# Odd pairs' scores in the other half of the partitions and in a second bank

### What does this kernel compute?

```python
for t in range(S):
    kt, vt, bt = (k_n[:, :, t], v[:, :, t], beta[:, :, t, None])
    y[:, :, t] = np.einsum('bhd,bhde->bhe', q[:, :, t], state)
    v_old = np.einsum('bhde,bhd->bhe', state, kt)
    state = state + bt[:, :, :, None] * np.einsum('bhd,bhe->bhde', kt, vt - v_old)
...
for e in range(E):                       # soft experts, all tokens
    h = np.maximum(x @ w1[e], 0.0)
    out += p[:, e:e + 1] * (h @ w2[e])
...
expert_idx = np.argmax(logits, axis=1)   # hard experts, one for each token
```

### What does the change do?

The scores of an even pair go where they went, into the first of the half chunk's two banks. Those of an odd pair go to the second bank, and there to the half of the partitions on which their keys and queries lie. One call makes the scores of all 16 pairs of a half chunk and signals after the last even and after the last odd pair. The masked products of the odd pairs are read from one half of the partitions and written to the other.

```diff
+    ROWS_HELD = (ROWS_FAR, ROWS_T)
...
+    def score_bank(c, ch, odd):
+        return score_banks[min(c, 1)][2 * ch + odd]
...
         def masked(c, v):
+            ch, odd = divmod(v, 2)
...
-            scores = score_banks[min(c, 1)][v]
-            for hh2, rows in enumerate(ROWS_FAR):
-                last = nc.vector.tensor_tensor(QP[rows, hh2, eight_pairs(v)[2], :], scores[rows],
-                                               upper[rows].unsqueeze(1).to_broadcast([HALF, 8, HALF]), ALU.mult)
+            for hh2, held in enumerate(ROWS_HELD[odd]):
+                last = nc.vector.tensor_tensor(QP[ROWS_FAR[hh2], hh2, NPAIR * ch + odd:NPAIR * ch + NPAIR:2, :],
+                                               score_bank(c, ch, odd)[held],
+                                               upper[held].unsqueeze(1).to_broadcast([HALF, 8, HALF]), ALU.mult)
             last.then_inc(p_ok, 1)
...
-        def scores(c, v):
-            ch, a0, _ = eight_pairs(v)
-            if v == 0:
+        def scores(c, ch):
+            if ch == 0:
                 pe.wait_ge(q_in, 32 * (c + 1))
                 if c:
                     pe.wait_ge(yy_ok, NCH * (c + 1))
-            if v >= 2 and c:
-                pe.wait_ge(p_ok, VN * c + v - 1)
-            dst = score_banks[min(c, 1)][v]
-            for a in range(8):
+            elif c:
+                pe.wait_ge(p_ok, VN * c + 2)
+            for a in range(NPAIR):
                 for hh2 in range(2):
-                    k, q = kT[ROWS_D[hh2], c % 2, a0 + a, ch, :], QP[ROWS_D[hh2], hh2, NPAIR * ch + a0 + a, :]
-                    last = nc.tensor.matmul(dst[ROWS_FAR[hh2], a, :], k, q, start=True, stop=True)
-            last.then_inc(p_mm, 1)
+                    k, q = kT[ROWS_D[hh2], c % 2, a, ch, :], QP[ROWS_D[hh2], hh2, NPAIR * ch + a, :]
+                    held = ROWS_HELD[a % 2][hh2]
+                    last = nc.tensor.matmul(score_bank(c, ch, a % 2)[held, a // 2, :], k, q, start=True, stop=True)
+                if a >= NPAIR - 2:
+                    last.then_inc(p_mm, 1)
...
                 if a in (4, 5):
-                    scores(c, 2 * (a - 4))
-                    scores(c, 2 * (a - 4) + 1)
+                    scores(c, a - 4)
```

More of the change, by code:

```diff
@@ L1374, in tensor @@
             gram(1, v)
-        for v in range(VN):
-            scores(0, v)
+        for ch in range(NCH):
+            scores(0, ch)
         pe.wait_ge(gr_ok, VN)
```

### Where does the old version spend its time?

The page is one execution under the profiler, slowest core; times in us unless marked ns, Lnnn a source line. Parts: engine busy times, 40 slices in busy tenths (PEclk is TensorE's granted clock), DMA queues, the critical chain, the costliest instruction groups (busy, mean ns, idle before and its releaser), DMA issues.

```text
span 1315.1 us, 29540 instructions
## 1 busy us (share of the span) xinstructions
PE 1273.0 (97%) x12132; PEld 1069.1 (81%) x12132; DVE 709.9 (54%) x1150; ACT 513.6 (39%) x876; POOL 577.8 (44%) x623
## 2 busy tenths in 40 slices
PE   5899999999999999999999999999999999999997
PEld 5778888888888878888777887888888888888886
DVE  8756565558565465555646547522364364625442
ACT  2323433353423534235432344333443344635442
POOL 2366334944259343593426824344354243323322
PEclk7799999999999999999999999999999999999999
DMA  7056225544354332444334332335454315534411
GB/s 242 31 131 215 95 81 140 165 128 74 101 130 162 115 82 93 130 152 126 69 99 125 107 97 77 73 116 201 118 104 135 113 37 193 172 133 132 141 34 30
DMA packets 69313, 154.40 MB, mean 117 GB/s; under 512 B 12305, under 2 KB 28600, under 8 KB 67784
## 3 DMA queue, kind: packets, MB, share of 16 engines
q1 hardware_dynamic: 63976, 141.04, 36.5%
q0 software_dynamic: 4352, 10.45, 2.4%
q10 hardware_dynamic: 864, 1.18, 0.5%
HBM read 139.59 MB, written 11.28 MB: 115 GB/s over the span
## 4 chain that ended last, share of the span: by engine, by line
PE 88%; DMA 3%; DVE 1%; issue 1%; SPq 0%; ACT 0%; POOL 0%; POOLq 0%; DVEq 0%; ACTq 0%
PE bank L1329 11%; PE bank L1330 10%; PE bank L1331 10%; PE bank L1316 10%; PE bank L1317 10%; PE bank L1318 10%; PE bank L1651 7%; PE bank L1666 3%; PE bank L1667 3%; PE bank L1673 3%; PE bank L1284 2%; PE bank L1243 2%; PE bank L1659 2%; PE bank L1180 2%; PE bank L1267 1%
## 5 line engine op out<-in xcount | busy, mean ns | idle before, releaser
L472 POOL TENSOR_TENSOR wsl<-raw,wsh 128x768 fp32r<-128x768 f32 x133 | 245.1, 1843 | 429.8 <-ACT wsh L602 429.7
L875 DVE SCALAR_TENSOR_TENSOR hl<-bank,hh 128x512 fp32r<-128x512 f32 x192 | 132.6, 690 | 396.3 <-ACT hh L606 395.5
L606 ACT ACTIVATE hh<-bank 128x512 fp32r<-128x512 f32 x192 | 114.8, 598 | 557.3 <-PE bank L1318 557.3
L1329 PE MATMUL bank<-hh,wsh 128*128 128x512 f32 x576 | 236.1, 410 | 0.9 <-DVE tmp L905 0.9
L1330 PE MATMUL bank<-hh,wsl 128*128 128x512 f32 x576 | 225.9, 392 | 1.7 <-issue 1.7
L1316 PE MATMUL bank<-xhl,wsh 128*128 128x512 f32 x576 | 224.8, 390 | 1.7 <-DMA xhl<-xhl 0.9
L1331 PE MATMUL bank<-hl,wsh 128*128 128x512 f32 x576 | 226.0, 392 | 0.0
L1317 PE MATMUL bank<-xhl,wsh 128*128 128x512 f32 x576 | 224.4, 390 | 0.0
L1318 PE MATMUL bank<-xhl,wsl 128*128 128x512 f32 x576 | 224.3, 389 | 0.0
L602 ACT ACTIVATE wsh<-raw 128x768 fp32r<-128x768 f32 x192 | 160.6, 837 | 19.2 <-DMA raw<-in_w_soft 19.1
L1329 PEld LDWEIGHTS bank<-hh,wsh 128*128 128x128 f32 x576 | 108.5, 188 | 26.4 <-issue 1.3
(11 more groups left out here) (206 smaller groups left out, 2010.0 us busy)
## 6 DMA issues: line engine op xcount, KB each, us to landing
raw<-in_w_soft SPq DMA_DIRECT2D x192, 384.0 KB, 3.1
rawT<-in_w_top SPq DMA_DIRECT2D x64, 384.0 KB, 5.2
QP<-in_q SPq DMA_DIRECT2D x12, 512.0 KB, 7.2
pb<-p_scratch SPq DMA_DIRECT2D x24, 256.0 KB, 3.7
kT<-in_k SPq DMA_DIRECT2D x5, 1024.0 KB, 5.2
vN<-in_vn SPq DMA_DIRECT2D x6, 768.0 KB, 5.0
kN<-in_kn SPq DMA_DIRECT2D x6, 768.0 KB, 5.3
sq<-in_ks SPq DMA_DIRECT2D x5, 768.0 KB, 5.2
```

The lines of the kernel that those rows point to most:

```text
L472: nc.gpsimd.tensor_tensor(wsl[:, n % WB, :], raw[:, n % RB, :], f32(wsh[:, n % WB, :]), ALU.subtract).then_inc(wlp_ok, 1)
L606: nc.scalar.activation(hh[:, n % 2, :], ps_h[n % 2][:, :], ACT.Relu).then_inc(hi_ok, 1)
L875: nc.vector.scalar_tensor_tensor(out=hl[:, n % 2, :], in0=ps_h[n % 2][:, :], scalar=0.0, in1=f32(hh[:, n % 2, :]), op0=ALU.max, op1=ALU.su ...
L1329: nc.tensor.matmul(o, wsh[:, w, cols], hh[:, n % 2, :], start=(f == 0), stop=False)
```

### How fast was the old version?

| what | value |
|---|---|
| time, median of 3 runs | 1309.12 us (1308.31 to 1314.41) |
| the profiled execution | 1316.82 us, span 1315.1 us |
| PE (TensorE matmul) busy | 1273.0 us, 97% |
| PEld (weight load) busy | 1069.1 us, 81% |
| DVE (VectorE) busy | 709.9 us, 54% |
| ACT (ScalarE) / POOL (GpSimd) busy | 513.6 us, 39% / 577.8 us, 44% |
| granted TensorE clock, mean | 0.979 of full speed |
| score matmuls (L1180) | 768 records, 128 ahead of the soft experts, 640 in ten slices of 64 |
| mask products (L835) | 48, median 688 ns, 4 in a slice |

### What was predicted before the run?

TensorE was taken to bound the kernel, 88% of the last-ending chain being matmuls. From 1309.1 us, 4 us for ten score slices and 0.5 us for chunk 0's scores gave 1304.6 us, range 1300.0 to 1309.8 us.

### What happened to the run time?

New time over old: 0.993, so faster.

| | before | after |
|---|---|---|
| time, median | 1309.12 us (1307.09 to 1314.41, 5 runs) | 1301.13 us (1297.95 to 1301.64, 5 runs) |
| ratio after / before | | 0.993, 95% interval 0.9914 to 0.9947 |
| the profiled execution | 1316.82 us, span 1315.1 us | 1297.95 us, span 1296.2 us |
| PE busy | 1273.0 us | 1253.3 us |
| DVE / ACT / POOL busy | 709.9 / 513.6 / 577.8 us | 708.7 / 514.0 / 577.9 us |

The account below looks back on a forecast made before the run.

Parts of the forecast that it names:

- TensorE sets the end, so a slice counts in full: Score slices between the soft experts' products: TensorE time saved there counts almost in full, ten times, about 4 us.
- Four blocks of the array in turn: Score matmuls: rotating through four array blocks instead of alternating between two lowers 29 ns a record to 22 to 23.
- 0.4 us for a slice: Each 2.01 us slice of 64 score records was to shrink by about 0.4 us, 4 us over ten.
- 22 to 23 ns: Pace expected for scores on four blocks: above the scan's 19 ns, because scores have 64 moving columns, not 48.
- Full overlap: Score slices: if the four blocks overlap fully, 16 ns a record, gain 8 us, 1301 us; no chance of its own.
- the far case: Score slices on four fully overlapping blocks: 16 ns a record, gain 8 us, 1301 us; no chance of its own.
- faster by over 0.5%: Whole kernel: outcome more than 0.5% faster, chance 0.27, against 0.68 within 0.5% and 0.05 slower by over 0.5%.
- the small number: Whole kernel: about 0.4 us less a slice, 4 us over ten; within 0.5% had chance 0.68.
- Half a microsecond from the scores of the first chunk: Chunk 0's scores, at half clock: perhaps 2 us shorter, counted as 0.5 us because ScalarE and VectorE follow with own work.
- The masks and the reads across the halves: VectorE's four masks behind each slice: may start only at the slice's end, but nothing is lost.
- the way to a slower kernel: Reads across halves twice as long: masks 2.81 to 4.2 us, TensorE loses 0.5 us a slice, 1314 us; slower side 0.05.

### Why was the prediction right in its mechanism and too small in its size?

**TensorE sets the end, so a slice counts in full: right.** The slices of scores became shorter by 9.2 us in sum, and the median fell by 8.0 us (7 to 11 us by the interval). Nothing was hidden by another engine; with the two loops of the scores exchanged, so that only one quarter of the array works at a time, the slices took 13.3 us more in sum and the kernel 14.7 us more.

**Four blocks of the array in turn, lower or upper rows by lower or upper columns, instead of two, are what speeds the scores: right, and the main cause of the result.** With the odd pairs only moved to the second bank, and their results left in the old half, the kernel took 1312.14 us against 1311.64 us and the slice 2.01 us as before. With all four blocks, in either order, the slice takes 1.09 us. With one block at a time it takes 3.34 us. What paces such small matmuls is their own block. Each matmul stands in the trace as two records, and a block takes a record every 58 to 59 ns, with one, two or four blocks in turn: with one the starts are 58 or 59 ns apart, with two 7 and 51 or 52 ns, with four 7, 7, 6 and 39 ns. Before, two blocks were busy all the time and two never. The Trainium skill, page TensorEngine Tiling (Array Packing), section 64×64 Mode (4 tiles), lists exactly these four tiles by source and result partitions, and its section Key Properties says that different tiles can load and multiply in parallel; the runs agree, 15.0 ns a record with four against 29.6 ns with two.

**0.4 us for a slice: this is the step that failed. It was 0.92 us.** The prediction took its pace for four blocks from two groups of small matmuls in the state recurrence (the scan), `recalled` and `changes`, which are interleaved over four blocks: 0.60 us for 32 records, 19 ns each. It raised that to 22 to 23 ns because scores have 64 moving columns and those 48. Both halves were wrong. The 0.60 us ran up to the first record of the next group, `outputs`, and that one does not follow at the pace of the stream. The next slice of the scan in the trace of the kernel before, cut:

```profile
167.70 0.61 PE L1243 MATMUL bank<-R,TT 64*64 64x48 f32 x14
168.12 0.26 PE L1267 MATMUL bank<-SU,kT 48*64 48x48 f32 x2
168.13 0.24 PE L1243 MATMUL bank<-R,TT 64*64 64x48 f32 x2
...
168.53 0.25 PE L1267 MATMUL bank<-SU,kT 48*64 48x48 f32 x2
168.72 0.65 PE L1284 MATMUL bank<-QP,SU 128*48 128x64 f32 x16
```

The last of the 32 records starts at 168.57 (the second of the two at 168.53), so their starts are (168.57 - 168.12) / 31 = 14.5 ns apart; then 0.15 us pass before the first of `outputs`, whose matmuls use all 128 rows and not 64. So a quarter of the stretch that was divided by 32 was a gap, not a pace. The Trainium skill, page TensorEngine Tiling (Array Packing), section Key Properties, says that a change of tiling mode, other than a change of tile, drains TensorE. The places of the gap agree: 0.15 us here and between a slice's last score and the next 128-row product, before and after the change, and none between two groups of 64 rows. That it is the time of a drain is not shown.

The pace for two blocks was misread the other way. `solved` was given 0.41 us for 16 records, 26 ns each; but its last two records start behind the first two of `recalled`, on blocks of their own, and from its own first start to its own last it ran at 0.45 us / 15 = 30 ns. So with 48 moving columns two blocks took 30 ns and four 14.5 ns a record, and with 64 they took 29.6 and 15.0 ns: the factor was two in the scan already. The moving columns made no difference because `solved` and `recalled` load 64 weight columns, as the scores do, and keep their blocks for the same 58 to 59 ns; only `changes`, with 48 of both, is at 45 ns. The two readings together made four blocks look worse than they are.

The order of the four blocks, the other difference between the scan and the scores, was ruled out: with the heads of odd pairs exchanged the slice stayed at 1.09 us and the kernel at 1303.55 us against 1311.64 us of before.

**Full overlap was named as the far case, 16 ns and 8 us, and not as the likeliest.** It is what happened: 15.0 ns, and 9.2 us in the ten slices. The measured 8.0 us fell to the side, faster by over 0.5%, that was given a chance of 0.27; the chances were put on the small number because of the 19 ns.

**Half a microsecond from the scores of the first chunk, which run ahead of the soft experts: no run shows it.** These scores did shrink, and by more than the 2 us that the prediction gave them. From the timelines of PE, before and then after:

```profile
30.94 7.49 PE L1180 MATMUL bank<-QP,kT 48*64 48x64 f32 x128
```

```profile
28.02 1.98 PE L1184 MATMUL bank<-QP,kT 48*64 48x64 f32 x64
32.37 1.99 PE L1184 MATMUL bank<-QP,kT 48*64 48x64 f32 x64 [2.38 <-issue]
34.39 3.84 PE L1371 MATMUL bank<-ones 128*128 128x128 bf16 x55
```

They take 3.97 us in two parts instead of 7.49 us. The fillers now start at 34.39 and not at 38.37 us, and the first small products behind them at 40.54, where they stood at 43.41; but they now wait 2.31 us for VectorE's transposed inverse, and the copy of their result on ScalarE begins at 47.90 instead of 48.73 us. The first product of the soft experts starts at 74.19 us against 74.76, and VectorE's inverse had already been 0.66 us ahead (its transpose began at 38.56 instead of 39.22 us). In the profiles of the other kernels that product does not follow the length of these scores: with one block at a time, where they ran 11.34 us, it started at 74.15 us; with the heads of odd pairs exchanged, where they were as short as in the changed kernel, at 76.81 us. So the 0.57 us between before and after is no sign that the term was right.

**The masks and the reads across the halves: right, no cost.** Four masks took 2.81 us before and after. They now start 0.37 us later than the next product, with over 1.8 us of idle time ahead of VectorE's next `h_low`. Twice as long across the halves, the way to a slower kernel, did not happen.

### What carries over to other kernels?

Small matmuls that leave part of the array empty are paced by the block that they use: list, for a stretch of them, which rows and which columns each one takes, and count the blocks in turn. If fewer than four of 64 x 64 are in turn, send the next result to the other half of the partitions and let the reader take it from there. The kernel here did so with a second bank, so that results from lower and upper rows never meet in the same bank and partitions; whether it would work without was not tried.

Read a pace from first start to last start within one group and one shape, never up to the next group's start: a gap made four blocks look slower there, and an overlap made two look faster. The mean duration of a record says nothing here: it stayed at 220 ns while the time taken fell by half.

### What did the runs show of the hardware?

- At full clock a block took a matmul record with 64 weight columns and 64 moving f32 columns every 58 to 59 ns, with one, two or four blocks in use. How often it takes one goes by the larger of the two counts. In the kernel before, from the distance between every second start of a group that uses two blocks in turn, between 100 and 800 us:

| weight columns | moving columns | group | ns until the same block takes the next record |
|---|---|---|---|
| 64 | 64 | scores | 58 to 59 |
| 64 | 48 | `solved`, `recalled` | 58 to 59 |
| 48 | 64 | `outputs` | 55 to 56 |
| 32 | 64 | scores with half of the weight columns (another kernel) | 55 to 57 |
| 48 | 48 | `changes` | 45 |
| 32 | 32 | the small products with `TT` (L1154) | 31 to 32 |

- So half of the weight columns, which made the scores' 58 to 59 ns into 56, gained little because 64 columns still streamed. The load is not free: with 48 moving columns, 64 instead of 48 weight columns cost 13 ns.
- The Trainium skill, page FP8 and Floating Point Precision, section TensorE Precision Notes, gives four passes for true FP32. By that page's figure, as an estimate, 4 x 64 columns at 2.4 GHz are 107 ns for a matmul, 53 ns for each of its two records, 4 x 48 columns 40 ns and 4 x 32 columns 27 ns a record; the trace has 3 to 5 ns more each time, which agrees but for that.
- Blocks that share rows overlapped as well as blocks that do not: 15.0 ns a record in both orders. The Trainium skill, page TensorE: Matmul & The Clock Gate, section The mechanism, says that a weight load overlaps with running matmuls only when its row group differs; for these four blocks no cost of that was seen.
- At the lower clock level (granted clock 0.50, the scores of the first chunk) a block took a record every 107 ns with one, two and four blocks in turn, 1.8 times the 58 to 59 ns at full clock. So most of that time goes with the clock, and not all.
- Where matmuls of 64 rows were followed by matmuls of 128 rows, 0.15 us passed from the last start to the next, behind the scores and behind the scan alike.
- A VectorE product of 64x512 f32 from PSUM took 0.69 us, as before, also when it was read from the other half of the partitions than the one that it writes.
- Short dips of the granted clock to 0.50 amid the soft and hard experts occurred three times in the profiled execution of before and not in that of after; the kernels with the second bank alone and with the heads exchanged had one and two. The three of before began between 0.1 us ahead of and 1.1 us behind the end of a wait of TensorE of 1.7 to 2.8 us, and each cost 1.4 to 1.5 us. After had its waits in the same places, 1.08 to 1.79 us long, without a dip; what decides it was not found.
